# Pool issues the loads and stores of its own weight sums

## The diff under test

Pool issues each load and store of the weight sums itself, right before and after the sums, and waits itself for what these transfers have to wait for. The sync engine's program loses them. The first load of a rise pair now waits for `mixed` in Pool's program; the first load of a fall pair comes after the third rise pair.

```diff
@@ sync engine
-            def load_quads(g):
-                after(sp, quads_stored, 16 * g)
-                sp.dma_start(quads[:, :, :], w_ch1[g]...).then_inc(quads_loaded, 16)
-            def store_quads(g):
-                sp.wait_ge(quad_steps, 4 * (g + 1))
-                sp.dma_start(quad_scratch[g]..., quads[:, :, :]).then_inc(quads_stored, 16)
...
-            def load_fall_quads(pair):
...
-            def store_fall_quads(pair):
...
-            load_quads(0)
             for j in range(HALVES - 1):
                 store_squares(j)
                 load_block_rows(j)
-                if j < C_PAIRS:
-                    store_quads(j)
-                if j + 1 < C_PAIRS:
-                    load_quads(j + 1)
-                if j in (2, 4, 6):
-                    load_fall_quads(j // 2 - 1)
-                elif j in (3, 5):
-                    store_fall_quads(j // 2 - 1)
...
-            store_fall_quads(2)
             spill(2)
...
-                if m == M4:
-                    load_fall_quads(3)
...
-                        elif (s, g, m) == (0, 2, M7):
-                            store_fall_quads(3)
-                        elif (s, g, m) == (0, 2, M3):
-                            load_fall_quads(4)
-                        elif (s, g, m) == (0, 3, M6):
-                            store_fall_quads(4)
-                        elif (s, g, m) == (0, 3, M4):
-                            load_fall_quads(5)
-                        elif (s, g, m) == (0, 4, M2):
-                            store_fall_quads(5)
@@ Pool
             pool.wait_ge(tok_loaded, 64)
+            pool.wait_ge(mixed, BATCH * D_TILES)
+            pool.dma_start(quads[:, :, :], w_ch1[0].rearrange("m k p n -> p (m k) n")).then_inc(quads_loaded, 16)
             split(tok1_hi[:, :, :], tok1_lo[:, :, :], tok1_raw[:, :, :],
                   10, tok_split, 1)
...
+            def load_rise_quads(pair):
+                after(pool, quads_stored, 16 * pair)
+                pool.dma_start(quads[:, :, :], w_ch1[pair]...).then_inc(quads_loaded, 16)
             def sum_rise_quads(pair):
                 pool.wait_ge(quads_loaded, 16 * (pair + 1))
                 sum_quads(pair, quads, quad_steps)
+                pool.wait_ge(quad_steps, 4 * (pair + 1))
+                pool.dma_start(quad_scratch[pair]..., quads[:, :, :]).then_inc(quads_stored, 16)
+            def load_fall_quads(pair):
+                e, use = fall_quads_use(pair)
+                if pair == 3:
+                    pool.wait_ge(tok2_ready, D_TILES * BATCH)
+                after(pool, fall_quads_stored[e], 16 * (use - 1))
+                pool.dma_start(fall_quads[e][:, :, :], w_ch2[pair]...).then_inc(fall_quads_loaded[e], 16)
             def sum_fall_quads(pair):
                 e, use = fall_quads_use(pair)
                 pool.wait_ge(fall_quads_loaded[e], 16 * use)
                 sum_quads(pair, fall_quads[e], fall_quad_steps)
+                pool.wait_ge(fall_quad_steps, 4 * (pair + 1))
+                pool.dma_start(fall_quad_scratch[pair]..., fall_quads[e][:, :, :]).then_inc(fall_quads_stored[e], 16)
             for pair in range(C_PAIRS):
                 sum_rise_quads(pair)
+                if pair + 1 < C_PAIRS:
+                    load_rise_quads(pair + 1)
                 if pair in (3, 5):
                     sum_fall_quads(pair // 2 - 1)
-            for pair in range(2, C_PAIRS):
+                if pair in (2, 4):
+                    load_fall_quads(pair // 2 - 1)
+            load_fall_quads(2)
+            sum_fall_quads(2)
+            for pair in range(3, C_PAIRS):
+                load_fall_quads(pair)
                 sum_fall_quads(pair)
```

More of the change, by code:

```diff
@@ L608, in _ @@
                          ).then_inc(tok_loaded, 16)
-            def load_quads(g):
-                after(sp, quads_stored, 16 * g)
-                sp.dma_start(quads[:, :, :], w_ch1[g].rearrange("m k p n -> p (m k) n")).then_inc(quads_loaded, 16)
-            def store_quads(g):
-                sp.wait_ge(quad_steps, 4 * (g + 1))
-                sp.dma_start(quad_scratch[g].rearrange("q p n -> p q n"), quads[:, :, :]
-                             ).then_inc(quads_stored, 16)
             def load_product(s, g, m):
@@ L884, in sum_quads @@
                 pool.tensor_tensor(a12, a12, a11, ALU.subtract).then_inc(steps, 1)
+            def load_rise_quads(pair):
+                after(pool, quads_stored, 16 * pair)
+                pool.dma_start(quads[:, :, :], w_ch1[pair].rearrange("m k p n -> p (m k) n")).then_inc(quads_loaded, 16)
             def sum_rise_quads(pair):
@@ L888, in sum_rise_quads @@
                 sum_quads(pair, quads, quad_steps)
+                pool.wait_ge(quad_steps, 4 * (pair + 1))
+                pool.dma_start(quad_scratch[pair].rearrange("q p n -> p q n"), quads[:, :, :]).then_inc(quads_stored, 16)
+            def load_fall_quads(pair):
[3 more added lines that the diff above has]
+                after(pool, fall_quads_stored[e], 16 * (use - 1))
+                pool.dma_start(fall_quads[e][:, :, :], w_ch2[pair].rearrange("m k p n -> p (m k) n")
+                               ).then_inc(fall_quads_loaded[e], 16)
             def sum_fall_quads(pair):
@@ L893, in sum_fall_quads @@
                 sum_quads(pair, fall_quads[e], fall_quad_steps)
+                pool.wait_ge(fall_quad_steps, 4 * (pair + 1))
+                pool.dma_start(fall_quad_scratch[pair].rearrange("q p n -> p q n"), fall_quads[e][:, :, :]
+                               ).then_inc(fall_quads_stored[e], 16)
             for pair in range(C_PAIRS):
                 sum_rise_quads(pair)
+                if pair + 1 < C_PAIRS:
+                    load_rise_quads(pair + 1)
                 if pair in (3, 5):
                     sum_fall_quads(pair // 2 - 1)
-            for pair in range(2, C_PAIRS):
+                if pair in (2, 4):
[4 more added lines that the diff above has]
+                load_fall_quads(pair)
                 sum_fall_quads(pair)
```

## What the kernel has to compute

```python
def _moe2_ref(x, w_tok1, w_tok2, w_ch1, w_ch2) -> np.ndarray:
    xt = x.transpose(0, 2, 1)
    h = np.maximum(xt @ w_tok1, 0.0) @ w_tok2
    u = x + h.transpose(0, 2, 1)
    h2 = np.maximum(u @ w_ch1, 0.0) @ w_ch2
    return (u + h2).astype(np.float32)

def reference(**kwargs):
    ...
    attn_out = _attn_ref(**attn_kwargs)
    B, H, S, D = attn_out.shape
    x = np.ascontiguousarray(attn_out.transpose(0, 2, 1, 3)).reshape(B, S, H * D)
    x = _moe_ref(x=x, **moe_kwargs)
    return _moe2_ref(x=x, **moe2_kwargs)
```

## Baseline

| what | value |
|---|---|
| time, median of 3 runs (lowest to highest) | 820.19 us (820.08 to 822.99) |
| the profiled execution: time, span | 819.77 us, 817.6 us |
| TensorE (PE) busy | 806.3 us, 99% of the span |
| VectorE (DVE) busy | 663.0 us, 81% |
| ScalarE (ACT) busy | 456.8 us, 56% |
| Pool busy | 145.0 us, 18% |
| queue q1 (SP): packets, share of 16 engines | 103008, 49.4% |
| one part load, 192 KB, issue to landing | 2.4 us |
| one load and one store of a rise pair, 768 KB each, issue to landing | 4.8 us and 4.8 us |
| one load and one store of a fall pair, 768 KB each, issue to landing | 6.5 us and 5.2 us |

### Its profile

One profiled execution on the slowest core, in us unless ns is written; L12 is line 12 of the kernel. 1 busy time (PEld: TensorE's weight loads), 2 busy tenths in 40 slices (PEclk: granted clock), 3 DMA queues, 4 the chain that ended last, 5 costly groups with the idle time before them and its releaser, 6 DMA issues.

```text
span 817.6 us, 13137 instructions
## 1 busy us (share of the span) xinstructions
PE 806.3 (99%) x4852; PEld 690.0 (84%) x4852; DVE 663.0 (81%) x1060; ACT 456.8 (56%) x687; POOL 145.0 (18%) x108
## 2 busy tenths in 40 slices
PE   9999999999999999999999999999999999999998
PEld 6545555589999999999999999988998889999997
DVE  5899999989977675866666589778879998779885
ACT  6999999957665453912114125344656644457551
POOL 0255657322000000024343320221000000000000
PEclk9999999999999999999999999999999999999999
DMA  7546765444321221326777654764375455543443
GB/s 182 162 131 172 199 162 134 99 108 124 94 67 48 61 70 40 117 87 184 227 215 238 189 169 163 236 234 148 108 246 173 135 181 171 147 138 107 147 122 127
DMA packets 103295, 119.79 MB, mean 147 GB/s; under 512 B 38880, under 2 KB 100928, under 8 KB 103232
## 3 DMA queue, kind: packets, MB, share of 16 engines
q1 hardware_dynamic: 103008, 118.73, 49.4%
q10 hardware_dynamic: 224, 0.23, 0.1%
HBM read 89.96 MB, written 28.96 MB: 145 GB/s over the span
## 4 chain that ended last, share of the span: by engine, by line
PE 73%; DVE 16%; issue 4%; DMA 3%; ACT 2%; SPq 1%; POOL 0%; DVEq 0%; POOLq 0%; ACTq 0%
PE psum L1716 20%; PE psum L1718 20%; PE psum L1717 20%; PE psum L1772 6%; PE psum L1728 4%; DVE part_lo L1409 2%; DVE seven_lo L1459 2%; PE psum L1799 2%; DMA part_raw<-quad_scratch 1%; DVE block_lo L1401 1%; DVE tile_sums L1186 1%; ACT ring L919 1%; DMA part_raw<-fall_quad_scratch 1%; PE psum L1730 1%; DVE cos_z L1292 1%
## 5 line engine op out<-in xcount | busy, mean ns | idle before, releaser
L1021 ACT ACTIVATE part_hi<-part_raw 128x384 fp32r<-128x384 f32 x168 | 84.4, 516 | 72.1 <-DMA part_raw<-fall_quad_scratch 36.1
L1409 DVE TENSOR_TENSOR part_lo<-part_raw,part_hi 128x384 fp32r<-128x384 f32 x168 | 96.5, 576 | 26.7 <-ACT part_hi L1021 26.6
L1716 PE MATMUL psum<-block_hi,part_hi 128*128 128x448 f32 x252 | 91.9, 365 | 3.5 <-DVE part_lo L1409 3.5
L1716 PE MATMUL psum<-seven_hi,part_hi 128*128 128x448 f32 x252 | 92.0, 365 | 1.2 <-DVE seven_lo L1459 0.7
L1717 PE MATMUL psum<-seven_lo,part_hi 128*128 128x448 f32 x252 | 91.3, 362 | 0.0
L1718 PE MATMUL psum<-block_hi,part_lo 128*128 128x448 f32 x252 | 91.2, 362 | 0.0
L1718 PE MATMUL psum<-seven_hi,part_lo 128*128 128x448 f32 x252 | 91.0, 361 | 0.0
L1717 PE MATMUL psum<-block_lo,part_hi 128*128 128x448 f32 x252 | 91.0, 361 | 0.0
L1772 PE MATMUL psum<-ring,values 128*32 128x448 f32 x768 | 81.4, 542 | 0.3 <-issue 0.3
L919 ACT ACTIVATE ring<-psum,score_scale 128x1344 f32<-128x1344 f32 (+1 forms) x48 | 75.3, 1568 | 8.3 <-PE psum L1730 5.4
L922 ACT ACTIVATE ring<-ring,cap_col 128x1344 f32<-128x1344 f32 (+1 forms) x48 | 77.1, 1607 | 1.6
(11 more groups left out here) (184 smaller groups left out, 2168.1 us busy)
## 6 DMA issues: line engine op xcount, KB each, us to landing
part_raw<-moe_w_ch SPq DMA_DIRECT2D x72, 192.0 KB, 2.4
kq_raw<-kq_t SPq DMA_DIRECT2D x47, 224.0 KB, 3.8
part_raw<-quad_scratch SPq DMA_DIRECT2D x48, 192.0 KB, 2.4
part_raw<-fall_quad_scratch SPq DMA_DIRECT2D x48, 192.0 KB, 2.4
values<-v SPq DMA_DIRECT2D x48, 112.0 KB, 3.4
inverse_rows<-inverse_scratch SPq DMA_DIRECT2D x12, 448.0 KB, 6.1
rows_scratch<-turned SPq DMA_DIRECT2D x112, 48.0 KB, 1.7
x_rows<-rows_scratch SPq DMA_DIRECT2D x28, 192.0 KB, 2.4
```

Source lines behind the costliest of these rows:

```text
L1021: act.activation(part_hi[SLOTS[q]][:, :], part_raw[SLOTS[q]][:, :], ACT.Copy).then_inc(part_hi_made, 1)
L1409: dve.tensor_tensor(part_lo[slot][:, :], part_raw[slot][:, :], part_hi[slot][:, :].bitcast(F32), ALU.subtract).then_inc(part_lo_made, 1)
L1716: pe.matmul(out, left[0], right[0], start=start, stop=False)
```

## Forecast, written ahead of the run

The prediction took TensorE to bound the kernel where the change acts, so only what feeds it could move the time. It summed 820.2 - 1 for the gain + about 0.3 for colliding queues = 819.5 us, range 817.3 to 823.5.

## Measured

New time over old: 0.9958, so close to no change.

| | before | after |
|---|---|---|
| time, median of 9 runs (lowest to highest) | 820.31 us (818.53 to 824.28) | 817.42 us (815.41 to 819.25) |
| ratio to before, 95% interval | | 0.9958 [0.9938, 0.9977] |
| profiled execution: time, span | 819.77 us, 817.6 us | 815.8 us, 813.6 us |
| Pool busy (its own transfers counted) | 145.0 us | 165.6 us |
| TensorE waits for `part_lo`, 480 us to the end | 3.7 us in 5 | 1.0 us in 2 |

The change makes the kernel 0.42% faster: 3.4 us by the ratio, 2.9 us by the two medians. The forecast was 819.5 us, less than 1 us faster.

What follows compares the result with a forecast made beforehand.

Steps and rivals of the forecast that it cites:

- its likeliest band (within 0.5%): Whole kernel: a time within 0.5% of the one before, chance 0.79; faster by more 0.04, slower by more 0.17.
- TensorE bounds the kernel: Where the change acts: TensorE idle none from 360 to 480 us, 2.06 us to 560, 1.52 us to 600.
- the part loads of 6.25 and 4.35 us: Chain of waits: two part loads issued behind a load and a store of weight sums; usual part load 2.4 us.
- some 2 us: Gain if both slow part loads went wholly, hidden but for TensorE waits of 1.2 us and less.
- the term of 1 us for the gain: Half of some 2 us, as the transfers remain and share the same DMA engines from a second queue.
- 0.3 us for collisions of the two queues: Added cost of about 0.3 us for transfers of two queues that collide.
- the rise would add nothing: Six rise pairs from 364 us on: Pool's added issuing and waiting should bring nothing new to TensorE.
- Pool's chain would end by 460 to 472 us: Six rise pairs end near 460 us, near 472 with a microsecond more per transfer; VectorE needs the last store at 484.16.
- its terms of 4.3, 5.2 and 4.8 us: One rise pair: load issue to sums 4.3 us, sums 5.2 us, store 4.8 us, taken as about 15 us.
- the fall sums near 545 us: Pool's sums of the falls end near 545 us instead of 555.6 us, as Pool has idle time.
- transfers issued by Pool that cost 3 us more each: Rival: rises end at 496 us, VectorE stands still 12 us, about 831 us; slower by over 0.5% had chance 0.17.

## Review

### Why the prediction was wrong in its cause and in its size

The kernel takes all 24 transfers of weight sums from the sync engine and has Pool issue them. It became 3.4 us faster by the ratio (0.9958 [0.9938, 0.9977]; the medians are 817.42 and 820.31 us). The prediction was 819.5 us, a gain of 0.7 us that it called within the noise. The measured time lies just inside its range of 817.3 to 823.5 us and the gain inside its likeliest band (within 0.5%), but a gain that is clear of the noise was not forecast; that the sign agrees is no merit of a forecast so near to no change.

The main cause of the gain is that the sync engine no longer stands in front of its three stores of fall pairs 3, 4 and 5 until Pool has summed them. That was 18.5 us of waiting between 500 and 572 us, the longest 8.4 us, in which the part loads behind those stores were not issued and TensorE ran out of parts three times. With the three waits put back, and no transfer with them, the kernel took 820.37 us (1.0008 of the kernel before). With all transfers left to the sync engine and only these three stores placed two to four part loads later in its program, it took 816.07 us (0.9955 [0.9941, 0.9969]).

- The prediction said that TensorE bounds the kernel and that only what feeds it can matter. Right: its idle time from 480 to 600 us fell by 2.75 us, and 3.75 us were won between two waits that both traces have.
- It said that the part loads of 6.25 and 4.35 us were late because they stood behind a load and a store of 768 KB in one queue. Wrong as the cause of the waits, and this is the step that failed. With the waits put back and a queue of its own for the large transfers, part loads landed after a median of 5.2 us and the gain was gone; with one queue and no wait, they landed after 2.6 us and the gain was there. The long landings came mostly in the bursts of loads behind a wait. One part load right behind a load of 768 KB still took 5.7 us without such a wait, but issued on time it cost nothing. The two rows were read off the chain of waits, which follows a transfer back only to its issue. Why the issue was late stands in the sync engine's own waits, 18.5 us for Pool; the prediction named these waits and gave them no price.
- It priced the whole gain at "some 2 us" and halved it, because transfers of two queues share the DMA engines. The halving follows from the wrong cause: the transfers did remain, but the waits went wholly, so the term of 1 us for the gain should have been over 3. The idle time in the three waits was 2.75 us and all of it went; 2 us was too little even for the idle time that the prediction itself counted (2.06 + 1.52 us). A wait also costs more than its idle column. At the wait of 1.17 us, the matmul before starts at 560.20 and the one behind the late one at 562.02 us, 1.82 us for two steps that take 0.40 us elsewhere, so 1.42 us. Taken the same way, the three waits cost 1.49, 0.58 and 1.42 us, 3.5 us of the 3.75.
- It allowed 0.3 us for collisions of the two queues. None can be told: the kernel without a second queue and the two with one that gain are within each other's intervals (0.9955, 0.9958, 0.9962), but these reach 1.1 to 1.6 us to either side.
- It said that the rise would add nothing, as TensorE has no idle time from 360 to 480 us, and that Pool's chain would end by 460 to 472 us. Right in that no wait came of it: the last rise store is issued at 452.41 us and, by the stores' median landing of 4.3 us, lands near 457 us (an estimate), ahead of VectorE's need at 483 us. The sum behind the forecast was loose: its terms of 4.3, 5.2 and 4.8 us are 14.3 us for a pair, so six from 364 us end at 450 and not at 460 us. It ended the fall sums near 545 us; they ended at 554.0. Pool issues the load of pair 3 at 514.52 us and then takes load, sums and store in turn, and the three fall loads took 6.7, 7.5 and 8.5 us until Pool could go on. That cost nothing.
- It gave a chance to transfers issued by Pool that cost 3 us more each. They don't: an issue keeps Pool busy about 0.77 us (0.92 us the first), and the rise loads and stores land after a median of 4.9 us, where they took 4.8 us from the sync engine.

The page "DMA: Bandwidth & Descriptors" of the Trainium skill, section "Anatomy of one DMA — SWDGE (gpsimd) path", fits a Pool transfer by 2.0 us and its bytes over 436 GB/s, an estimate of 3.8 us for 768 KB. The shortest rise load or store here took 3.8 us, which agrees; the median, beside other traffic, was 4.9 us.

What made the whole change safe is that it moved both parts. With only the rise transfers given to Pool the kernel was slower than before (824.83 us, ratio 1.0057 [1.0029, 1.0085]): Pool now waits for its own transfers, its sums of the first fall pair come 15 us later, and the sync engine, which kept their store, stands 19.4 us in front of it with block squares behind; TensorE idled for 5.94 us, and its granted clock was 0.53 in the 6 us behind. The trace with these numbers is of that kernel with the three last fall stores placed later too (825.28 us). With the first two fall stores placed later as well, 825.28 became 819.16 us. That this is the whole cause isn't shown: 3 us to the best kernels stayed. In the trace, which is of the longest execution, a wait of 2.91 us near 490 us took their place; how much of it is the edit's own late loads, and how much Pool's transfers or sums, stays open.

### What to carry to other kernels

An engine that issues transfers for others took its program in order here: a store that waited for a slow producer held up every load behind it, for up to 8.4 and 19.4 us, whether or not they had to do with each other. Look in that engine's own waits for a producer's name before blaming the queue, and first try to move the store a few issues later, which here gave the whole gain by three changed lines. If transfers are handed to the producer, hand over all that wait for it, as a producer that now waits for its own transfers can be later for everyone else (15 us here).

### What the runs showed of the hardware

- A long landing isn't by itself a sign of a slow queue. Part loads of 192 KB landed after a median of 2.6 us where they were issued one by one, 4.4 us where they came in bursts after two waits, and 5.2 us in bursts beside Pool's transfers. One that was issued alone, 1.1 us behind a load of 768 KB in the same queue, took 5.7 us.
- TensorE's granted clock fell to its lower level, 1.2 GHz, behind single long waits (2.44, 2.91 and 5.94 us), which so cost more than their length. After the 5.94 us (the kernel with the rise transfers on Pool and the last fall stores later), by stage. The columns are the stretch and its length, then busy us and instructions of PE, PEld, DVE, ACT and POOL, then granted clock, DMA share and GB/s:

```profile
449.00:455.00 6.00, 0.11 (x1) 0.00 (x0) 0.72 (x2) 2.70 (x4) 0.75 (x1) 0.90 1.06 359
455.00:461.00 6.00, 5.95 (x17) 5.33 (x18) 5.67 (x8) 2.33 (x6) 4.67 (x4) 0.53 0.10 31
461.00:470.00 9.00, 9.00 (x47) 8.43 (x46) 6.70 (x9) 0.00 (x0) 5.00 (x6) 1.00 0.87 272
```

  In 455 to 461 us it started 17 matmuls where other stretches of 6 us have some 30, which is 2.6 us lost beside the 5.94. In the kernel with the three waits put back the clock was 0.50 from 564 to 567 us, behind a wait of 2.44 us:

```profile
564.00:567.00 3.00, 3.00 (x9) 2.69 (x9) 0.82 (x3) 1.53 (x4) 0.00 (x0) 0.50 0.96 319
```

  In the kernel with the fall stores 0 and 1 also later it was 0.62 from 490 to 493 us, behind the wait of 2.91 us. The waits of up to 1.24 us in the kernel before left the clock at 1.00.
- VectorE took longer for a subtraction while Pool summed. The kernel before, where Pool's sums had ended at 480.8 us:

```profile
482.88 1.36 DVE L1569 TENSOR_TENSOR rows_lo<-rows_raw,rows_hi 128x1152 fp32r<-128x1152 f32 x1
```

  The kernel with the fall stores 0 and 1 also later, where TensorE waits behind this chain near 490 us:

```profile
485.66 2.08 DVE L1574 TENSOR_TENSOR rows_lo<-rows_raw,rows_hi 128x1152 fp32r<-128x1152 f32 x1
```

  Pool was busy with sums for 4.54 of the 10 us from 480 to 490 us there. The page "SBUF — State Buffer" of the Trainium skill, section "SBUF: two separate sides", says that VectorE with two inputs in SBUF and Pool take turns at one pair of ports for whole instructions. The 0.72 us more is less than one of Pool's steps (1.0 to 1.2 us), which agrees with a wait for part of one; no run here took the two apart.
